# Sink attention and two mixtures on one core: split fp32r head pairs, and the first mixture in chunks of 2, 3, 3, 2, 2 tiles

## The chip, the core and the metric

The kernel runs on 1 core of one Trainium2 chip. The metric is the device time of one execution in microseconds (us), lower is better. Before the change three runs took 978.99, 979.12 and 980.77 us, so the median is 979.12 us.

## What is computed

Attention with 2 batches, 8 heads, 768 positions and head size 64, in which a query sees the first 4 keys (the sinks) and the 128 keys up to its own position. Its output is a matrix x of 1536 tokens by 512. A first mixture runs every token through all 4 experts (512 to 1024 to 512, with a relu between) and adds them up with gates. A second mixture sends each token to the one of 8 experts whose normalised embedding fits best.

```python
scores = np.where(keep, scale * q @ k.T, -1e9)
a = exp(scores - max); a = a / (sum(a) + 1e-09)
x = (a @ v), heads side by side                    # 1536 x 512
p = domain_probs / (domain_probs.sum(-1) + 1e-09)
x1 = sum over 4 experts of p[:, e] * (relu(x @ w1[e]) @ w2[e])
logits = normalised(x1) @ normalised(emb).T / tau
expert_idx = argmax(logits); gate_w = softmax(logits)[expert_idx]
out = gate_w * (relu(x1 @ w1b[expert_idx]) @ w2b[expert_idx])
```

## The kernel before

The 1536 tokens are 12 tiles of 128. Every engine runs through one list, `plan`, and picks from it its own part of each step, in the order of the list; semaphores join the engines. So the order in the list is the order on each of the five queues.

All products of the mixtures are made from split operands: a matrix is held as a high part and a low part of type fp32r, and the helper `three` (L1090) issues three matmuls, high by high, high by low and low by high. For this ScalarE makes the high parts (`hTh` at L704, weights at L690) and VectorE the low ones (`hTl` at L903, weights at L889). Of the first expert's weights GpSimd makes the low parts (L573).

Attention goes head by head with plain fp32 operands (96 heads in 12 tiles). `score` (L1139) multiplies q with two blocks of keys; VectorE scales and masks the scores (L836) and takes the maximum (L842), ScalarE takes the exponential with its sum (L669). `turn` (L1150) transposes the two blocks of weights on TensorE, ScalarE copies them out (L678), and `weigh` (L1172) multiplies them with v. `turn_sinks` and `weigh_sinks` (L1158, L1183) do the sinks four heads at a time. When the eight heads of a tile are done, VectorE divides by the sums (L863), and `turn_tile` (L1190) transposes the tile, which is then split into `xTh` and `xTl` (L683, L871).

The first three tiles of attention run alone. Then comes expert 0 of the first mixture in four chunks of three tiles (`up` 128x384 into hidden units, `down` 128x512 back), each beside the attention of the next three tiles. Then experts 1, 2 and 3 run, each over all four chunks, with no attention beside. So each expert's weights are loaded and split once: 8 pieces of 512 KB through a ring of three slots, `ring_a`. During the last expert each finished tile is stored, transposed (L1231) and multiplied with the embeddings (L1240).

After the last tile comes the routing: GpSimd makes eight constants (L583 to L596), VectorE ranks the tokens (from L933), TensorE counts and sorts by matmul. The second mixture takes slots of 128 tokens, gathers them, and loads an expert's weights when it changes. The change leaves it as it is.

Of the kernel before, what the change touches and what calls it, by code (L numbers as in the profile page):

```python
# [16 lines left out]
P = 128  # L17
KEEP = 3.0e38
MASKED = -1.0e9


def is_near(n_sink, window):

    return 1 <= window <= P + 1 and 0 <= n_sink <= 16


def sinks_beside(n_sink, window):
    return n_sink if is_near(n_sink, window) else 0
# [15 lines left out]
def gated_sink_attention_moe_moe(nc, n_sink, window, qT, kT, v, probs, w1a, w2a, emb, tau, w1b, w2b, out, x1):  # L44
# [10 lines left out]
    CT = 3  # L55
    C = CT * P
    NC = G // CT
    SLOTS = G + EB - 1
    HEADS = G * H
    RING_A = 3  # L60
    RING_B = 12
    PIECE = F
# [4 lines left out]

    near = is_near(n_sink, window)
    BESIDE = sinks_beside(n_sink, window)
    GH = H // 2  # L70
    NG = H // GH
    if near:
        key_blocks = [[j for j in (i - 1, i) if j >= 0] for i in range(NB)]
        beside = [BESIDE if i >= 2 else 0 for i in range(NB)]
        KV = 3
        pattern_of = [min(i, 2) for i in range(NB)]
    else:
        key_blocks = [list(range(NB)) for i in range(NB)]
        beside = [0] * NB
        KV = NB  # L80
        pattern_of = list(range(NB))
    cols_of = [P * len(key_blocks[i]) + beside[i] for i in range(NB)]
    wide = max(cols_of)
    SCORE_BANKS = -(-wide // 512)
    ROUNDS = -(-max(len(k) for k in key_blocks) // 4)
# [5 lines left out]
    TURN_LAG, WEIGH_LAG = (2, 4) if near else (1, 2)  # L91
    SB, PT = (4, 3) if near else (2, 2)
    EARLY = 5

    def first_use(g):

        b, i = divmod(g, NB)
        if near:
            return [(b, i)]
        return [(b, j) for j in range(NB)] if i == 0 else []  # L100

    def kv_slot(b, j):
        return (b * NB + j) % KV

    def kv_count(b, j):
        return (b * NB + j) // KV + 1

    def rounds_of(i):
        blocks = key_blocks[i]
        return [blocks[k:k + 4] for k in range(0, len(blocks), 4)]  # L110

    def has_sinks(g):
        return beside[g % NB] > 0

    def attention_order():
        late, done = [], 0
        for n in range(HEADS + WEIGH_LAG):
            if n < HEADS:  # L120
                g, h = divmod(n, H)
                if h == H // 2 and g >= 1 and g + 1 < G:
                    yield ("load_qkv", g + 1)
                if BESIDE and g % NB == 0 and h >= WEIGH_LAG:
                    each = -(-H // (H - WEIGH_LAG))
                    at = h - WEIGH_LAG
                    yield ("load_sink_values", g, range(at * each, min(H, (at + 1) * each)))
                yield ("score", g, h)
                yield ("tick", done)
            if 0 <= n - TURN_LAG < HEADS:  # L130
                g, h = divmod(n - TURN_LAG, H)
                for r in range(len(rounds_of(g % NB))):
                    yield ("turn", g, h, r)
                if h % GH == GH - 1 and has_sinks(g):
                    yield ("turn_sinks", g, h // GH)
                yield ("tick", done)
            if n >= WEIGH_LAG:
                g, h = divmod(n - WEIGH_LAG, H)
                for r in range(len(rounds_of(g % NB))):
                    yield ("weigh", g, h, r)  # L140
                if h % GH == GH - 1 and has_sinks(g):
                    yield ("weigh_sinks", g, h // GH)
                if h == H - 1:
                    yield ("finish_tile", g)
                    late.append((g, n + 2))
            if late and (late[0][1] == n or n == HEADS + WEIGH_LAG - 1):
                yield ("turn_tile", late.pop(0)[0])
                done += 1
            yield ("tick", done)

    def mixture_order(e, c):
        last_chunk = c == NC - 1
        for f in range(FT):
            yield ("up", e, c, f, 0)
            yield ("tick",)
            yield ("up", e, c, f, 1)
            if c == 0 and e and f % 2 == 0:
                yield ("split_a", e, W1P + f // 2)
            yield ("tick",)
        for t in range(CT):  # L160
            g = c * CT + t
            for part in range(FT):
                yield ("down", e, c, t, part)
                if e == EA - 1 and g and part == 3:
                    yield ("tile_out", g - 1)
                if e == EA - 1 and g > 1 and part == 0:
                    yield ("tile_logits", g - 2)
                if last_chunk and e + 1 < EA and part == 1 and t == 0:
                    yield ("split_a", e + 1, 0)
                if last_chunk and e + 1 < EA and part == 4:  # L170
                    yield ("split_a", e + 1, t + 1)
                yield ("tick",)
        if e == EA - 1 and last_chunk:
            yield ("norms", 0, G - 1)
            yield ("tile_logits", G - 2)
            yield ("tile_out", G - 1)
            yield ("norms", G - 1, G)
            yield ("tile_logits", G - 1)

    plan = []  # L180
# [9 lines left out]
    if near:  # L190
        k = 0
        while go_on_attending() < CT:
            if k == 6 * H:
                plan.append(("prepare",))
            if k % 9 == 4 and k // 9 < WP:
                plan.append(("split_a", 0, k // 9))
            k += 1
    else:
        while go_on_attending() is not None:
            pass  # L200
        plan.append(("prepare",))
        for k in range(WP):
            plan.append(("split_a", 0, k))
    mixture_steps = 2 * FT + CT * FT
    attention_steps = 3 * CT * H
    given = 0
    for c in range(NC):
        k = 0
        for step in mixture_order(0, c):
            if step[0] != "tick":  # L210
                plan.append(step)
                continue
            target = c * attention_steps + EARLY + -(-(k + 1) * attention_steps // mixture_steps)
            while given < target and c + 1 < NC:
                go_on_attending()
                given += 1
            if c + 1 == NC and k == 2:
                plan.append(("norm_embeddings",))
            if c + 1 == NC and k == 9:
                plan.append(("turn_embeddings",))  # L220
            k += 1
# [3 lines left out]
    for e in range(1, EA):  # L225
        for c in range(NC):
            plan += [step for step in mixture_order(e, c) if step[0] != "tick"]
# [28 lines left out]
    def tile_nth(e, g):  # L256
        return e * G + g + 1
# [1118 lines left out]
```

## Time and profile before

| | us |
|---|---|
| median of 3 runs | 979.12 |
| the profiled execution | 978.49 |
| its span | 976.8 |
| TensorE matmul busy | 930.0 |
| TensorE weight load busy | 801.0 |
| VectorE busy | 363.1 |
| ScalarE busy | 302.2 |
| GpSimd busy | 86.8 |

The profiled execution is 1.7 us longer than its span and 0.6 us below the median of the runs. A matmul's busy time runs from its start to its modelled end, and matmuls overlap; so its duration is not what it costs. What it costs is the distance from its start to the start of the next one, which the timeline shows. A "+ forms" group mixes shapes; below, groups are kept apart by shape.

### The profile page before, as it was taken

Reading aid. Unit: us, or ns where it says so; the run is one execution under the profiler, and the core shown is the slowest. Engines: PE = TensorE matmul, PEld = TensorE weight load, DVE = VectorE, ACT = ScalarE, POOL = GpSimd, SP = SyncE. Lnnn points to the kernel's source line nnn. Section 1 sums busy time; section 2 is a strip of 40 time slices with the busy share of each in tenths; the row PEclk is TensorE's granted clock in tenths of the full one; section 3 lists DMA queues with packets and bytes.
Section 4 is the critical chain, followed back from the end, with each engine's and each line's share of the span. In section 5 each row is a group of like instructions: output and inputs, shape, how many; then the busy total and the mean of one; then the engine's idle time right before and its main releaser. Section 6 shows DMA issues by size and latency. Waiting matters only on the chain. (4 is left out here: it accounts for less than half of the span.)

```text
span 976.8 us, 12447 instructions
## 1 busy us (share of the span) xinstructions
PE 930.0 (95%) x4760; PEld 801.0 (82%) x4760; DVE 363.1 (37%) x641; ACT 302.2 (31%) x643; POOL 86.8 (9%) x158
## 2 busy tenths in 40 slices
PE   6999999999999999999999999999996499999995
PEld 5877878878879889988998899899895378788884
DVE  3432434444433322213411133221122646856552
ACT  4532333333323211102310122221222435746451
POOL 7320001000000000000000000000000301121210
PEclk9999999999999999999999999999998699999999
DMA  5420011010000310002200003000000736929250
GB/s 176 138 90 1 34 34 34 34 41 26 33 1 1 114 59 1 1 1 85 88 1 1 0 5 104 22 19 26 22 11 32 264 146 235 337 67 354 60 202 23
DMA packets 30039, 71.34 MB, mean 73 GB/s; under 512 B 3575, under 2 KB 3591, under 8 KB 29968
## 3 DMA queue, kind: packets, MB, share of 16 engines
q1 hardware_dynamic: 22560, 55.07, 16.2%
q10 hardware_dynamic: 4320, 7.95, 2.4%
q0 software_dynamic: 3088, 7.40, 2.2%
q8 instruction: 41, 0.67, 0.3%
q14 instruction: 30, 0.25, 0.1%
HBM read 64.12 MB, written 7.08 MB: 73 GB/s over the span
## 5 line engine op out<-in xcount | busy, mean ns | idle before, releaser
L1091 PE MATMUL bank<-xTh,w1h 128*128 128x384 f32 x512 | 177.0, 346 | 1.5 <-DVE xTl L871 1.5
L1093 PE MATMUL bank<-xTh,w1l 128*128 128x384 f32 x512 | 172.3, 336 | 0.0
L1092 PE MATMUL bank<-xTl,w1h 128*128 128x384 f32 x512 | 172.2, 336 | 0.0
L1091 PE MATMUL bank<-w2h,hTh 128*128 128x512 f32 x384 | 159.3, 415 | 0.0
L704 ACT ACTIVATE hTh<-bank 128x384 fp32r<-128x384 f32 x128 | 62.8, 491 | 305.9 <-PE bank L1093 305.9
L1093 PE MATMUL bank<-w2h,hTl 128*128 128x512 f32 x384 | 151.5, 395 | 0.0
L1092 PE MATMUL bank<-w2l,hTh 128*128 128x512 f32 x384 | 151.4, 394 | 0.0
L903 DVE SCALAR_TENSOR_TENSOR hTl<-bank,hTh 128x384 fp32r<-128x384 f32 x128 | 71.3, 557 | 174.6 <-ACT hTh L704 174.6
L1091 PEld LDWEIGHTS bank<-xTh,w1h 128*128 128x128 f32 x512 | 96.8, 189 | 5.7 <-issue 2.8
L1092 PEld LDWEIGHTS bank<-xTl,w1h 128*128 128x128 f32 x512 | 97.0, 189 | 0.6
L1093 PEld LDWEIGHTS bank<-xTh,w1l 128*128 128x128 f32 x512 | 96.8, 189 | 0.0
L669 ACT ACTIVATE s_sb<-s_sb,negmax 128x260 f32<-128x260 f32 (+2 forms) x96 | 47.3, 493 | 155.9 <-DVE negmax L842 155.9
L917 DVE SCALAR_TENSOR_TENSOR acc<-bank,gates_a,acc 128x512 f32<-128x512 f32 x36 | 27.0, 751 | 173.7 <-PE bank L1093 173.7
L1093 PEld LDWEIGHTS bank<-w2h,hTl 128*128 128x128 f32 x384 | 72.0, 188 | 17.7
L1091 PEld LDWEIGHTS bank<-w2h,hTh 128*128 128x128 f32 x384 | 72.2, 188 | 17.4 <-issue 1.0
L1139 PE MATMUL bank<-k_sb,q_sb 64*128 64x128 f32 (+1 forms) x352 | 79.3, 354 | 4.7 <-DMA k_sb<-kT 4.3
L1092 PEld LDWEIGHTS bank<-w2l,hTh 128*128 128x128 f32 x384 | 72.2, 188 | 13.2
L1139 PEld LDWEIGHTS bank<-k_sb,q_sb 64*128 64x128 f32 x352 | 57.5, 230 | 23.0 <-issue 13.0
L836 DVE SCALAR_TENSOR_TENSOR s_sb<-bank,masks 128x260 f32<-128x260 f32 (+2 forms) x96 | 38.7, 403 | 96.4 <-PE bank L1139 96.4
L1172 PEld LDWEIGHTS bank<-v_sb,pt_sb 128*128 128x128 f32 x352 | 61.6, 232 | 2.6
L1172 PE MATMUL bank<-v_sb,pt_sb 128*128 128x64 f32 x352 | 59.5, 297 | 0.0
L1091 PE MATMUL bank<-w1h,xsTh 128*128 128x512 f32 x120 | 50.3, 419 | 2.9 <-DVE xsTl L1038 1.4
(166 smaller groups left out, 1114.1 us busy)
## 6 DMA issues: line engine op xcount, KB each, us to landing
ring_b<-w1b SPq DMA_DIRECT2D x32, 512.0 KB, 4.9
ring_b<-w2b SPq DMA_DIRECT2D x32, 512.0 KB, 8.5
ring_a<-w1a SPq DMA_DIRECT2D x16, 512.0 KB, 3.6
ring_a<-w2a SPq DMA_DIRECT2D x16, 512.0 KB, 3.6
x<-acc SPq DMA_DIRECT2D x12, 256.0 KB, 2.0
k_sb<-kT ACTq DMA_DIRECT2D x10, 264.0 KB, 3.0
q_sb<-qT ACTq DMA_DIRECT2D x10, 256.0 KB, 2.7
v_sb<-v ACTq DMA_DIRECT2D x10, 256.0 KB, 3.4
```

The source lines that it names most:

```text
L669: eng.activation(s, s, ACT.Exp, bias=negmax[:, g % 2, h:h + 1], scale=1.0, accum_out=expsum[:, g % 2, h:h + 1]).then_inc(exped, 1)
L704: eng.activation(hTh[:, f, :], bk[:, 0:C], ACT.Relu).then_inc(h_hi, 1)
L836: eng.scalar_tensor_tensor(out=s_sb[:, n % SB, lo:hi], in0=bk[:, 0:hi - lo], scalar=SCALE, in1=masks[:, at + lo:at + hi], op0=ALU.mult, op ...
L903: eng.scalar_tensor_tensor(out=hTl[:, f, :], in0=bk[:, 0:C], scalar=0.0, in1=hTh[:, f, :].bitcast(F32), op0=ALU.max, op1=ALU.subtract).the ...
L917: eng.scalar_tensor_tensor(out=acc[:, g, :], in0=bk[:, :], scalar=gates_a[:, g, e:e + 1], in1=acc[:, g, :], op0=ALU.mult, op1=ALU.add).the ...
L1091: eng.matmul(o, ah, bh, start=start, stop=False)
L1092: eng.matmul(o, ah, bl, start=False, stop=False)
L1093: return eng.matmul(o, al, bh, start=False, stop=stop)
L1139: last = eng.matmul(bk[:, at % 4 * P:at % 4 * P + m], q_sb[rows, g % 2, pair], k_sb[rows, kv_slot(b, j), h // 2, 0:m], start=True, stop=True)
L1172: last = eng.matmul(out_bank[:, h * DH:(h + 1) * DH], pt_sb[:, n % PT * ROUNDS + r, at * P:(at + 1) * P], v_sb[:, kv_slot(b, j), h * DH:(h ...
```

## The change

1. Attention goes by pairs of heads (48 units). q, k and v are split into fp32r parts. q comes twice, on partitions 0 to 63 and 64 to 127; the upper copy holds the low part, so that one matmul over 128 partitions gives (qh+ql) by kh, and a second one (qh+ql) by kl. Both blocks of keys and the sinks lie side by side: 260 columns.
2. The probabilities are divided by their sum ahead of the transposes, by GpSimd (`scale`), and split after them (ScalarE high, VectorE low). `weigh` uses v as the stationary operand and the turned probabilities of both heads (256 columns) as the moving one, three matmuls a block. Its output is already transposed, so `turn_tile` and `xt` go; `x_out` copies it into `xTh` and `xTl`.
3. VectorE's mask and maximum become one instruction with a running minimum. Four masks are made instead of three. One bank serves all transposes of probabilities, a `misc` bank the rest.
4. The chunks are 2, 3, 3, 2, 2 tiles. Each chunk goes through all four experts before the next one, forwards and backwards in turn, so that neighbouring chunks share an expert: weights are loaded and split 16 times instead of 4. Attention of the next chunk is spread over all four experts of a chunk.
5. Tiles of x1 are stored, transposed and multiplied with the embeddings chunk by chunk, by ScalarE's DMA queue; the logits are copied out of the bank by VectorE. The embeddings and gates are prepared ahead of everything, and GpSimd makes the routing constants after the first expert's weights.
6. The inputs q and k are laid out in pairs, twice over the partitions, on the host.

```diff
+    CHUNKS = [2, 3, 3, 2, 2] if is_near(n_sink, window) else [3, 3, 3, 3]
...
+    for c in range(NC):
+        experts = list(range(EA)) if c % 2 == 0 else list(range(EA))[::-1]
+        uses += [(c, e) for e in experts]
+    loads = [u for u in range(len(uses)) if u == 0 or uses[u][1] != uses[u - 1][1]]
...
-    TURN_LAG, WEIGH_LAG = (2, 4) if near else (1, 2)
-    SB, PT = (4, 3) if near else (2, 2)
+    SB = 2 if near else 1
+    TURN_LAG, WEIGH_LAG = (1, 2) if near else (0, 0)
...
+        for t in range(CHUNKS[c]):
             for part in range(FT):
+                yield ("down", u, t, part)
+                if last_of_chunk and t and part == 2:
+                    yield ("turn_x1", FIRST[c] + t - 1)
+                at = t * FT + part
+                if new_next and at % 4 == 1 and at // 4 < W1P:
+                    yield ("split_w", load_of[u + 1], at // 4)
...
+    plan = [("embeddings",), ("prepare",)]
...
+        if near and k % 7 == 6 and k // 7 < W1P:
+            plan.append(("split_w", 0, k // 7))
...
+            while given < ahead and given * total < ticks * ahead * 21 // 20:
                 go_on_attending()
...
+                    for h in range(2):
+                            eng.matmul(o, q_hl[:, head, :], k_h[:, head, lo:hi], start=True, stop=False)
+                            last = eng.matmul(o, q_hl[:, head, :], k_l[:, head, lo:hi], start=False, stop=True)
...
+                        last = three(eng, o, v_h[:, slot, pair_cols(p)], v_l[:, slot, pair_cols(p)],
+                                     pt_h[:, n % SB, r, both], pt_l[:, n % SB, r, both],
...
+                    eng.copy(pt_h[:, n % SB, r, 0:full], turn_bank[:, 0:full]).then_inc(pt_hi, 1)
...
+                    once.wait_ge(r_made, n + 1)
+                    eng.tensor_tensor(s, s, expsum[:, n % SB, :].unsqueeze(2).broadcast_to([P, 2, cols]),
+                                      ALU.mult).then_inc(scaled, 1)
...
+                            last = eng.tensor_tensor_reduce(
+                                out=s_sb[:, n % SB, h, lo:hi], in0=bk[:, 0:hi - lo], in1=masks[:, at + lo:at + hi],
+                                scale=-SCALE, scalar=3.0e38, op0=ALU.add, op1=ALU.min, accum_out=into[:, n % SB, h:h + 1])
...
+                    eng.dma_start(x1[g * P:(g + 1) * P, :], acc[:, t, :]).then_inc(stored[g], 16)
```

## Rows read from the trace of the kernel before

**Rows 1.** Stretches: start:end, length, busy by engine, PEclk, DMA share, GB/s.
```profile
0.00:78.10 78.10, 68.42 (x260) 55.44 (x260) 29.50 (x80) 33.97 (x100) 33.30 (x58) 1.00 0.39 126
...
91.30:290.00 198.70, 196.58 (x1148) 163.95 (x1148) 84.72 (x204) 68.12 (x222) 12.87 (x55) 1.00 0.09 29
290.00:745.80 455.80, 455.80 (x2344) 410.67 (x2343) 116.93 (x173) 90.81 (x167) 0.00 (x0) 1.00 0.10 31
745.80:770.50 24.70, 5.58 (x61) 4.53 (x59) 16.66 (x43) 7.25 (x10) 8.60 (x14) 0.59 0.36 125
```

**Rows 2.** Timeline (start, duration, what): TensorE in the first mixture, steady.
```profile
599.97 0.33 PE L1092 MATMUL bank<-xTl,w1h 128*128 128x384 f32 x1
600.15 0.33 PE L1093 MATMUL bank<-xTh,w1l 128*128 128x384 f32 x1
...
626.06 0.39 PE L1092 MATMUL bank<-w2l,hTh 128*128 128x512 f32 x1
626.29 0.40 PE L1093 MATMUL bank<-w2h,hTl 128*128 128x512 f32 x1
...
627.23 0.95 PE L1240 MATMUL bank<-enT,q_sb 128*128 128x8 f32 x8
```

**Rows 3.** Timeline: TensorE, attention inside the mixture, after 91 us.
```profile
98.51 0.71 PE L1139 MATMUL bank<-k_sb,q_sb 64*128 64x128 f32 x4
99.15 0.45 PE L1091 MATMUL bank<-xTh,w1h 128*128 128x384 f32 x1
99.43 0.34 PE L1092 MATMUL bank<-xTl,w1h 128*128 128x384 f32 x1
...
100.55 0.56 PE L1172 MATMUL bank<-v_sb,pt_sb 128*128 128x64 f32 x4
101.04 0.69 PE L1183 MATMUL bank<-sink_v,sink_t 16*128 16x256 f32 x2
```

**Rows 4.** Timeline: TensorE, attention alone, and the mixture's first matmuls.
```profile
42.98 1.23 PE L1139 MATMUL bank<-k_sb,q_sb 64*128 64x128 f32 x4
44.14 0.69 PE L1150 MATMUL bank<-ident,s_sb 128*128 128x128 f32 x2
...
78.56 0.52 PE L1092 MATMUL bank<-xTl,w1h 128*128 128x384 f32 x1
78.88 0.52 PE L1093 MATMUL bank<-xTh,w1l 128*128 128x384 f32 x1
...
91.60 0.34 PE L1093 MATMUL bank<-xTh,w1l 128*128 128x384 f32 x1
91.77 0.34 PE L1091 MATMUL bank<-xTh,w1h 128*128 128x384 f32 x1
```

**Rows 5.** Groups by shape: busy, mean ns; idle before and its releaser.
```profile
L836 DVE SCALAR_TENSOR_TENSOR s_sb<-bank,masks 128x260 f32<-128x260 f32 x64 | 27.3, 426 | 65.0 <-PE bank L1139 65.0
L889 DVE TENSOR_TENSOR w1l<-ring_a,w1h 128x1024 fp32r<-128x1024 f32 x12 | 14.4, 1220 | 1.4 <-ACT w1h L690 1.4
L871 DVE TENSOR_TENSOR xTl<-bank,xTh 128x512 fp32r<-128x512 f32 x12 | 8.3, 692 | 19.6 <-ACT xTh L683 19.6
L683 ACT CAST xTh<-bank 128x512 fp32r<-128x512 f32 x12 | 7.0, 586 | 14.6 <-PE bank L1190 14.6
L690 ACT CAST w1h<-ring_a 128x1024 fp32r<-128x1024 f32 x16 | 16.1, 1043 | 12.0 <-DMA ring_a<-w1a 12.0
L704 ACT ACTIVATE hTh<-bank 128x384 fp32r<-128x384 f32 x128 | 62.8, 491 | 305.9 <-PE bank L1093 305.9
L573 POOL TENSOR_TENSOR w1l<-ring_a,w1h 128x1024 fp32r<-128x1024 f32 x4 | 9.5, 2378 | 4.3 <-ACT w1h L690 4.3
```

**Rows 6.** DMA issues: form and count, KB each, median us to landing.
```profile
ring_a<-w1a SPq DMA_DIRECT2D x16, 512.0 KB, 3.6
...
acc<-emb POOLq DMA_DIRECT2D x1, 16.0 KB, 4.8
```

**Rows 7.** Timeline: VectorE's first step of the routing.
```profile
751.06 0.17 DVE L933 TENSOR_SCALAR r<-norm 128x12 f32<-128x12 f32 x1 [2.87 <-POOL row_no L596]
```

More of the change, by code:

```diff
@@ L112, in has_sinks @@
-    def has_sinks(g):
-        return beside[g % NB] > 0
-    def attention_order():
[L118 to L136, printed above, removed]
-            if n >= WEIGH_LAG:
[L138 to L149, printed above, removed]
@@ L188, in go_on_attending @@
         return None
[L190 to L206, printed above, removed]
-    for c in range(NC):
-        k = 0
-        for step in mixture_order(0, c):
+    k = 0
+    while (done := go_on_attending()) is not None:
+        if near and done == CHUNKS[0]:
+            break
+        if near and k % 7 == 6 and k // 7 < W1P:
+            plan.append(("split_w", 0, k // 7))
+        k += 1
+    for k in range(min(k // 7, W1P) if near else 0, W1P):
+        plan.append(("split_w", 0, k))
+    for c in range(NC):
+        mixture = [s for u in range(len(uses)) if uses[u][0] == c for s in mixture_order(u)]
+        total = sum(s[0] == "tick" for s in mixture)
+        ahead = 3 * PAIRS * CHUNKS[c + 1] if c + 1 < NC else 0
+        ticks = given = 0
+        for step in mixture:
             if step[0] != "tick":
@@ new lines, in gated_sink_attention_moe_moe @@
+        xTh = [sb(f"xTh{k}", [P, KT, CMAX], F32R, first if near else ctx) for k in range(XB)]
+        xTl = [sb(f"xTl{k}", [P, KT, CMAX], F32R, first if near else ctx) for k in range(XB)]
+        raw_qk = sb("raw_qk", [P, RAWS, 2, 2, P], F32, where)
+        raw_v = sb("raw_v", [P, D], F32, where)
+        q_hl = sb("q_hl", [P, H, P], F32R, where)
+        k_h = sb("k_h", [P, H, KW], F32R, where)
+        k_l = sb("k_l", [P, H, KW], F32R, where)
+        v_h = sb("v_h", [P, VV, D], F32R, where)
@@ L1165, in pe_program @@
[L1165 to L1176 removed]
+                    n, rounds = g * PAIRS + p, rounds_of(i)
@@ new lines, in pe_program @@
+                    _, g, half = step
+                    once.wait_ge(sink_lo, half_turn_nth["turn_sinks", g, half])
+                    once.wait_ge(vs_lo, g // NB + 1)
+                    for p in (2 * half, 2 * half + 1):
+                        last = eng.matmul(out_bank[:, p % 2 * 2 * P:(p % 2 + 1) * 2 * P], v_s[:, p, :],
+                                          sink_t[:, :].unsqueeze(1).broadcast_to([96, 2, P]), start=False, stop=p % 2 == 1)
+                    last.then_inc(weighed_s, 1)
```

1147 lines of the change are left out of this document (636 added, 511 removed).

## The prediction, made before the changed kernel ran

> **What bounds the kernel now.** I read the busy times by stretch first. From 290.0 to 745.8 us TensorE is busy for all of its 455.8 us, while VectorE is busy for 117 and ScalarE for 91 [rows 1]. From 91.3 to 290.0, where attention runs inside the mixture, it is idle for 2.1 of 198.7 us. The one large hole is the routing, 745.8 to 770.5, with 5.6 us busy. The second mixture after it is not touched. So up to 745.8 the time is TensorE's own work, and I need its cost per matmul. That is not the duration in the rows but the distance between starts: 0.173 us for 384 columns (599.97 to 600.15, to the rounding of the rows), 0.2335 for 512 (0.23), and about 0.11 for a matmul of 8 columns (eight, the last of which lasts 0.26, in 0.95) [rows 2]. The last is the floor that loading 128 columns of weights sets.
>
> Attention is dearer. Its four passes of a head's scores in fp32 take 0.64 us from 98.51 to the next kind of matmul at 99.15, and the mixture's first matmul behind an attention step takes 0.28 instead of 0.173 [rows 3]. One thing the busy shares hide: before 91 us everything takes twice as long. The same score step takes 1.16 us at 42.98, and the 384-column matmul 0.32 at 78.56, and 0.17 from 91.60 on [rows 4]. The table of stretches gives a clock of 1.00 for 0 to 78.1 [rows 1], but by these distances TensorE was at its 1.2 GHz level there, and at 2.4 GHz from 91.3 on.
>
> The stage from 78.1 (first `up`) to 745.8 can be added up. `up`: 1536 x 0.173 = 265.7. `down`: 1152 x 0.2335 = 269.0. x1's transposes and logits: 48 + 96 matmuls at 0.10 = 14. The 13.2 us at the lower clock cost half of their length, 6.6. What is left of 667.7 is 112.4 us for the 68 heads whose scores were not yet made: 1.65 us a head, 3.3 a pair, switching included.
>
> **Part 1, attention by pairs.** A pair's scores: 4 matmuls of 260 columns instead of 8 passes. Fp32r with 256 columns is in no row. From both sides: not below the floor of 0.11, not above the 0.173 of 384 columns. I take 0.118, since 384 and 512 lie on a line of 0.47 ns a column that meets 0.113 at 256, and 384's price in proportion is 0.116. Scores: 4 x 0.12 = 0.48 (before 8 x 0.11 and a 0.2 gap each). Transposes: 4 x 0.11 = 0.44, unchanged. `weigh`: 6 x 0.118 = 0.71 instead of 8 x 0.11. `turn_tile`'s share of 0.11 goes. Sinks: half a transpose and one 256-column matmul, 0.17. That is 1.8. Three switches a pair instead of six, at about 0.11 on the mixture's side and as much behind the scores, add 0.5: 2.3 us a pair against 3.3. The tiles at the start of the second batch have fewer keys: 4 pairs at 1.3 and 4 at 2.1.
>
> **Part 2, the chunks.** The columns of `up` stay the same in sum. Two of the five chunks have 384 columns (768 matmuls, 132.9 us), three have 256 (1152 matmuls at 0.1165 = 134.2): 267 us against 265.7. `down` is the same. So chunks of two cost next to nothing if 256 columns cost 0.118, and that is the weakest number here.
>
> **Part 3, weights 16 times.** 12 more loads are 96 more pieces. ScalarE's part of one is 1.04 us, VectorE's 1.22 [rows 5]: 100 and 117 us more, 50 MB more to read. None of it is on TensorE. In a two-tile chunk one expert takes TensorE 11.2 us of `up` and 11.2 of `down`, and in the first chunk attention of three tiles lies beside, 12 pairs over four experts: 4 x 22.4 + 12 x 2.3 = 117 us. VectorE has there 24 pieces (29 us; the first 8 are GpSimd's), 32 low parts of h at about 0.42 (13), 8 tiles of 512 columns at 0.7 (6) and, a pair, two masked minima at 0.43, `pt_l` at 0.69 and some 1.3 of small ones (34): 82 us, 70%. ScalarE: 32 x 1.04 + 32 x 0.37 + 12 x 3.3 = 85 us, 73% [rows 5]. Both hold, but their queues are strict, so some waits must show. The four w1 pieces of the next expert can only be split in the 11.2 us of `down`. Three lie in the ring; the fourth's DMA starts when the first slot is free, some 3 us in, lands 3.6 us later [rows 6], and is split by 9.1 us. About 2 us are to spare in each of 9 such changes. Also, SP issues q and k, v and weight pieces in one order, each behind a wait for a split; a late split holds the loads behind it. And one bank now serves all `turn` steps: a pair's `turn` waits for the low part of the pair before, and the `up` or `down` behind it on TensorE waits too. In the mixture a pair has some 9 us for that, against a loop of 4.4 (part 4), so alone it costs nothing there. I take 8 us of stalls for all this, between 0 and 35.
>
> **Part 4, the start.** Before, the mixture starts at 78.1 after three tiles of attention. Now it waits for two, but the embeddings and gates stand ahead of them on every queue. The embedding's DMA lands 4.8 us after its issue [rows 6], then come a square, a table load and a square root, three steps of VectorE, four transposes and a copy, and the gates: first scores at about 11.5 us. From there the step is set by a loop over engines, not by one: `turn` of a pair (1.15 us for four transposes at 1.2 GHz), `pt_h` 0.59, `pt_l` 0.69, sum and reciprocal 0.45, GpSimd's scaling of 520 columns at 2.32 ns (2378 ns for 1024) 1.2, five semaphores 0.3: 4.4 us a pair [rows 4, 5]. With one block of keys it is 2.8. The eight pairs and the lag of the next tile take 33 us, filling 4, the last `x_out` 1.6. Between them GpSimd makes four w1 low parts at 2.38 us in line with its scalings, about 1.5 us each on the loop: 6 us. Together 56 us. Bounds: 46 if the queues overlap the splits, 70 if loop and splits add up wholly. I expect TensorE to be at 1.2 GHz until some 13 us after the first `up`, as before [rows 4].
>
> **Part 5, x1 and routing.** Storing, transposes and logits move with the chunks, at the same 14 us. ScalarE now issues 12 DMAs at 0.4 us, hidden by its slack. In the routing VectorE waited 2.87 us for GpSimd's constants [rows 7]; those are made early now. In turn x1's last copy waits for the square, which writes the same buffer (0.5 us), and VectorE copies the last logits (0.3), and the square root needs a table again, beside the last tile. It starts some 1 us earlier; bounds -3 to +2.
>
> **The sum.** Mixture 267 + 269; attention 8 tiles x 4 x 2.3 + 5.2 + 8.4 = 87, less 2 for steps already done at the start of `up`: 85; x1 14; lower clock 6.6; stalls 8: 649.6 us behind a start at 56: 705.6 instead of 745.8. That is 40.2 less, with the routing 41.2: a span of 935.6, an execution of 937.3. The median lies 0.6 above the profiled execution: 938 us.
>
> **Rivals.**
> A (stalls at the expert changes). The fourth piece comes too late when VectorE or ScalarE is behind with attention, and every `up` waits. With a landing of 4.8 us [rows 6] and one attention step ahead of it, each of the 9 changes costs 2 to 4 us and the bank waits in chunk 1 as much again: 35 us of stalls, 965 us. For it: 70% load on two strict queues. Against: in 91.3 to 290 such queues left TensorE 2.1 us idle, at 43% and 34% load.
> B (GpSimd and VectorE get in each other's way). GpSimd now scales 48 times for 1.2 us beside VectorE's splits, each with two operands in SBUF. In the trace of before, GpSimd's splits ran only up to 60 us and VectorE's came from 315 us on, so they never met. If each scaling waits half a split, 0.6 us, the loop at the start grows by 6 us, and GpSimd's steps inside the mixture hold up some turns: 950 us. The Trainium skill states this rule (SBUF — State Buffer, Who interferes with whom): a VectorE instruction with two SBUF inputs and a GpSimd one that reads SBUF share a read port, and whichever starts first keeps the other waiting.
> C (256 columns are not cheaper). A matmul might cost 0.173 us at 256 columns too, because the weight load or the switch of weights holds it. Then `up` costs 1152 x 0.056 = 64.5 us more and some 220 of `weigh` 12 more: 1014 us, slower. It decides from 0.147 us a matmul on, where 1372 x 0.03 = 41 us eat the gain. Against it: matmuls of 8 to 128 columns start 0.11 apart, so the load is not the limit above that. The Trainium skill (TensorE: Matmul & The Clock Gate, Back-to-back issue gap) gives N / 2.4 + 2.5 ns, 109 ns for 256 columns; by that the time would be about 10 us lower. For 512 it says 216, where the trace has 233.
> D (the clock rises while attention is alone). Its matmuls are fp32r with 256 columns now, of the kind that raised it at 91 us. Then 6.6 us and some of the start go: 928 us.
>
> **Chances.** The forecast (926 to 952) 0.58; A 0.17; B 0.07; D, or a shorter start, 0.10; C or another stall that costs over 41 us 0.08. Slower is 0.08 (C alone 0.05), no change 0.02, faster 0.90; 0.2% is about what a measurement of this kernel can tell. The range takes in D, B and most of A, so 915 to 972.
>
> **What would show it.** Distances of 0.115 to 0.12 us between 256-column `up` matmuls; the first `up` at 46 to 70 us, with the idle time before `turn` put down to GpSimd's scaling; no wait above 1 us of `up` for `w1l`; the last `down` near 706; VectorE and ScalarE near 70% busy in the first chunk. I am wrong if 256 columns cost over 0.13, or TensorE is idle for more than 20 us between the first `up` and the routing.

## The result and the profile after

The changed kernel takes 930.21 us (median of 4 runs, 928.70 to 932.28) where the kernel before takes 979.88 us: 0.9495 of it, with a 95% interval of 0.9472 to 0.9517. The forecast was 938, in a range of 915 to 972. The profiled execution has a span of 930.6 us. Its page begins:

```profile
PE 847.8 (91%) x4848; PEld 753.7 (81%) x4848; DVE 524.6 (56%) x973; ACT 446.6 (48%) x889; POOL 191.1 (21%) x227
...
PEclk9779999999999999999999999999995799999999
...
ring_a<-w1a SPq DMA_DIRECT2D x64, 512.0 KB, 3.5
```

The table of stretches, with the columns of [rows 1], cut at the first `up` (60.4), near the end of the first chunk (185), ahead of the last stall (546), at the last `down` (697) and behind the routing:

```profile
0.00:60.40 60.40, 25.25 (x108) 21.77 (x109) 30.34 (x98) 35.41 (x96) 40.91 (x61) 0.80 0.42 134
60.40:185.00 124.60, 115.48 (x760) 105.40 (x761) 85.86 (x177) 70.95 (x166) 46.19 (x56) 0.97 0.49 157
185.00:546.00 361.00, 360.86 (x2067) 331.22 (x2066) 199.37 (x399) 168.86 (x370) 62.70 (x72) 1.00 0.34 110
546.00:697.00 151.00, 147.96 (x956) 135.04 (x955) 79.98 (x123) 64.89 (x113) 3.51 (x6) 0.99 0.40 129
697.00:721.00 24.00, 5.43 (x56) 3.99 (x54) 16.44 (x44) 7.26 (x10) 6.52 (x6) 0.60 0.37 130
721.00:930.60 209.60, 192.83 (x908) 156.28 (x908) 112.58 (x135) 99.25 (x134) 31.26 (x28) 0.96 0.51 183
```

TensorE bounds the mixture as before: idle for 0.14 us of 361 in the middle, though VectorE's load there went from 26% (117 of 455.8 us) to 55%. What is new is the idle time at both ends of the mixture: 9.1 us between 60.4 and 185, and 3.0 behind 546. Set beside before, by stage:

| | before | after |
|---|---|---|
| first scores | 4.3 | 13.5 |
| first `up` | 78.1 | 60.4 |
| first `up` to last `down` | 667.0 | 636.5 |
| to the second mixture's first matmul (routing) | 25.4 | 24.1 |
| second mixture | 206.3 | 209.5 |

17.7 us came from the earlier start and 30.5 from the shorter mixture; the routing gave 1.3, and the second mixture took 3.2 back.

The granted clock of the first stretch, 0.80, is too high: up to 29 us the record shows 1.00, but matmuls of 256 columns started 0.21 us apart there (27.08 to 27.30), so TensorE was at its 1.2 GHz level, as in [rows 4].

The groups of TensorE by shape, with the columns of [rows 5]:

```profile
L1243 PE MATMUL bank<-xTh,w1h 128*128 128x256 f32 x384 | 112.1, 292 | 14.3 <-DVE w1l L1040 9.2 <-DVE xTl L1031 3.9 <-DVE hTl L1045 1.2
...
L1243 PE MATMUL bank<-xTh,w1h 128*128 128x384 f32 x256 | 86.8, 339 | 0.0
```

All of `up`'s waiting lies at 256 columns, so in the two-tile chunks, and most of it is for `w1l`, the next expert's low part. (The 3.9 us for `xTl` are the wait before the first `up`.) The last of the four `w1` pieces is asked for at step 13 of `down`, counted from 0. A two-tile chunk has 16 such steps and a three-tile chunk 24, so only the two-tile ones have little time left after it. The timeline of TensorE (start, duration, what) gives the distances, answering to [rows 2] and [rows 3]:

```profile
262.24 0.28 PE L1301 MATMUL bank<-k_h,q_hl 128*128 128x256 f32 x1
262.36 0.28 PE L1302 MATMUL bank<-k_l,q_hl 128*128 128x256 f32 x1
262.48 0.28 PE L1301 MATMUL bank<-k_h,q_hl 128*128 128x256 f32 x1
262.60 0.28 PE L1302 MATMUL bank<-k_l,q_hl 128*128 128x256 f32 x1
262.71 0.39 PE L1243 MATMUL bank<-w2h,hTh 128*128 128x512 f32 x1
...
265.82 0.38 PE L1311 MATMUL bank<-ident,s_sb 128*128 128x128 f32 x2
265.96 0.42 PE L1243 MATMUL bank<-xTh,w1h 128*128 128x384 f32 x1
266.22 0.33 PE L1244 MATMUL bank<-xTl,w1h 128*128 128x384 f32 x1
...
270.23 0.28 PE L1243 MATMUL bank<-pt_h,v_h 128*128 128x256 f32 x1
270.35 0.28 PE L1244 MATMUL bank<-pt_l,v_h 128*128 128x256 f32 x1
270.47 0.28 PE L1245 MATMUL bank<-pt_h,v_l 128*128 128x256 f32 x1
270.58 0.34 PE L1243 MATMUL bank<-xTh,w1h 128*128 128x384 f32 x1
```

A matmul of 256 columns starts 0.12 us after the last one (262.24 to 262.71 for four, 270.23 to 270.58 for three), and behind it the mixture goes on at once: 0.11 us after the last, no switch. Only behind the transposes (265.96 to 266.22, 0.26 instead of 0.173) is one left.

Where `up` waits, the timelines of TensorE, ScalarE and VectorE around the largest wait read:

```profile
120.33 0.40 PE L1245 MATMUL bank<-w2h,hTl 128*128 128x512 f32 x1
124.14 0.38 PE L1243 MATMUL bank<-xTh,w1h 128*128 128x256 f32 x1 [3.41 <-DVE w1l L1040]
...
126.90 0.41 PE L1244 MATMUL bank<-xTl,w1h 128*128 128x256 f32 x1
127.11 0.41 PE L1245 MATMUL bank<-xTh,w1l 128*128 128x256 f32 x1
```
```profile
117.76 0.40 ACT L777 CAST k_h<-raw_qk 128x256 fp32r<-128x256 f32 x1
120.73 0.51 ACT L803 ACTIVATE s_sb<-s_sb,negmax 128x260 f32<-128x260 f32 x1 [2.56 <-DVE negmax L1001]
...
121.73 1.03 ACT L834 CAST w1h<-ring_a 128x1024 fp32r<-128x1024 f32 x1
```
```profile
119.44 0.72 DVE L983 TENSOR_TENSOR q_hl<-raw_qk,q_hl 64x256 fp32r<-64x256 f32 x1
120.19 0.43 DVE L1001 CUSTOM_DVE_ANT_0 s_sb<-bank,masks 128x260 f32<-128x260 f32 x1
...
122.86 1.23 DVE L1040 TENSOR_TENSOR w1l<-ring_a,w1h 128x1024 fp32r<-128x1024 f32 x1 [1.88 <-ACT w1h L834]
```

And the weight pieces' loads in the stretch from 106 to 125 us, by tile (durations of an issue, then first and last start):

```profile
L526 SPq DMA_DIRECT2D ring_a<-w1a x3: 328/328/328, 106.4 to 111.0; - x3
```

The fourth `w1` piece was issued at 111.0 and, at 3.5 us to landing, lay in the ring from about 114.5 on. Its cast began at 121.73. ScalarE stood idle for 2.56 us before that, in front of an attention exponential that waited for VectorE's minima. These stood on VectorE behind the third piece's low part (117.25), `xTl` (118.67) and `q_hl`. So not the DMA but the order on two strict queues made `up` wait. The same pattern stands at 157.30, with 2.85 us (piece issued at 144.4, cast at 154.89), and at 551.25, with 2.92 us (issued at 541.4, cast at 548.84). After the first and the last of the three, TensorE ran at its 1.2 GHz level for a while: 0.21 us between matmuls of 256 columns (126.90 to 127.11) instead of 0.12. The stretches show its extent, in the two last lines; the two first are from the start:

```profile
32.80:53.20 20.40, 13.62 (x57) 12.14 (x57) 12.98 (x37) 13.22 (x37) 13.54 (x11) 0.50 0.39 119
...
56.70:63.40 6.70, 3.00 (x14) 3.03 (x15) 4.32 (x10) 2.13 (x7) 4.37 (x4) 0.50 0.47 141
...
124.90:128.20 3.30, 3.30 (x18) 3.29 (x18) 1.20 (x3) 1.38 (x4) 0.00 (x0) 0.50 0.44 160
551.70:555.00 3.30, 3.30 (x18) 3.30 (x17) 0.58 (x2) 1.05 (x2) 0.00 (x0) 0.50 0.54 161
```

At the start, the views of GpSimd and of VectorE show a second thing:

```profile
12.60 0.72 POOL L655 TENSOR_TENSOR k_l<-raw_qk,k_h 128x256 fp32r<-128x256 f32 x1
...
30.62 1.26 POOL L669 TENSOR_TENSOR v_s<-raw_vs,v_s 32x512 fp32r<-32x512 f32 x1
31.95 0.73 POOL L655 TENSOR_TENSOR k_l<-raw_qk,k_h 128x256 fp32r<-128x256 f32 x1
...
33.50 2.35 POOL L693 TENSOR_TENSOR w1l<-ring_a,w1h 128x1024 fp32r<-128x1024 f32 x1 [0.81 <-ACT w1h L834]
35.80 1.23 POOL L677 TENSOR_TENSOR s_sb<-s_sb,expsum 128x512 f32<-128x512 f32 x1
```
```profile
16.90 0.42 DVE L983 TENSOR_TENSOR q_hl<-raw_qk,q_hl 64x256 fp32r<-64x256 f32 x1 [0.99 <-ACT q_hl L773]
...
22.90 1.88 DVE L1025 TENSOR_SCALAR expsum<-expsum 128x2 f32<-128x2 f32 x1
...
33.69 2.43 DVE L983 TENSOR_TENSOR q_hl<-raw_qk,q_hl 64x256 fp32r<-64x256 f32 x1 [0.55 <-ACT q_hl L773]
```

The same VectorE step that takes 0.42 us at 16.90 takes 2.43 at 33.69, and ends (36.12) some 0.3 us after GpSimd's split (35.85). This is the kind of meeting that rival B names. Two small steps (L1025, two elements a partition) met other splits of GpSimd: 1.88 us at 22.90 and 1.39 at 57.89, instead of 0.16. With the 2.0 us at 33.69 that is 5.0 us on VectorE's queue before the first `up`.

The waits of TensorE from 0 to 60 us (total, times, longest) blame GpSimd's scaling most:

```profile
PE bank L1311 <- POOL s_sb L677: 12.8, 8, 3.3
PE bank L1301 <- POOL k_l L655: 8.9, 4, 4.3
PE bank L1278 <- DVE acc L965: 8.6, 1, 8.6
```

### The profile page after: what moved, and what is told of

It is laid out like the page before. It is cut to its first block and busy times, and to the rows that moved or that the text cites. A ratio compares the mean times of both kernels' runs of the same rounds, so it can differ in the third digit from the quotient of the medians.

```text
span 930.6 us, 13533 instructions
## 1 busy us (share of the span) xinstructions
PE 847.8 (91%) x4848; PEld 753.7 (81%) x4848; DVE 524.6 (56%) x973; ACT 446.6 (48%) x889; POOL 191.1 (21%) x227
## 5 line engine op out<-in xcount | busy, mean ns | idle before, releaser
L1243 PE MATMUL bank<-xTh,w1h 128*128 128x256 f32 (+1 forms) x640 | 198.8, 311 | 14.3 <-DVE w1l L1040 9.2
L1245 PE MATMUL bank<-xTh,w1l 128*128 128x256 f32 (+1 forms) x640 | 195.9, 306 | 0.0
L1244 PE MATMUL bank<-xTl,w1h 128*128 128x256 f32 (+1 forms) x640 | 195.9, 306 | 0.0
L1243 PEld LDWEIGHTS bank<-xTh,w1h 128*128 128x128 f32 x640 | 123.0, 192 | 17.1 <-DVE w1l L1040 11.0
L1045 DVE SCALAR_TENSOR_TENSOR hTl<-bank,hTh 128x256 fp32r<-128x256 f32 (+1 forms) x160 | 75.6, 475 | 94.7 <-ACT hTh L840 93.9
L840 ACT ACTIVATE hTh<-bank 128x256 fp32r<-128x256 f32 (+1 forms) x160 | 67.7, 426 | 127.6 <-PE bank L1245 124.7
L677 POOL TENSOR_TENSOR s_sb<-s_sb,expsum 128x520 f32<-128x520 f32 (+2 forms) x48 | 52.1, 1085 | 310.3 <-DVE expsum L1026 310.3
L1040 DVE TENSOR_TENSOR w1l<-ring_a,w1h 128x1024 fp32r<-128x1024 f32 x60 | 73.8, 1237 | 29.7 <-ACT w1h L834 29.3
L1040 DVE TENSOR_TENSOR w2l<-ring_a,w2h 128x1024 fp32r<-128x1024 f32 x60 | 73.9, 1232 | 27.9 <-ACT w2h L834 27.9
L834 ACT CAST w1h<-ring_a 128x1024 fp32r<-128x1024 f32 x64 | 65.8, 1045 | 11.8 <-DMA ring_a<-w1a 11.6
L834 ACT CAST w2h<-ring_a 128x1024 fp32r<-128x1024 f32 x64 | 66.5, 1039 | 0.0
```

What stands on the lines that cost most here:

```text
L677: eng.tensor_tensor(s, s, expsum[:, n % SB, :].unsqueeze(2).broadcast_to([P, 2, cols]), ALU.mult).then_inc(scaled, 1)
L834: eng.copy(split_of(k)[0], ring_a_piece(l, k)).then_inc(w_hi, 1)
L840: eng.activation(hTh[:, f, 0:cols], moe_bank[moe_no["up", u, f] % 3][:, 0:cols], ACT.Relu).then_inc(h_hi, 1)
L1040: eng.tensor_tensor(lo, ring_a_piece(l, k), hi.bitcast(F32), ALU.subtract).then_inc(w_lo, 1)
L1045: eng.scalar_tensor_tensor(out=hTl[:, f, 0:cols], in0=moe_bank[moe_no["up", u, f] % 3][:, 0:cols], scalar=0.0, in1=hTh[:, f, 0:cols].bitca ...
L1243: eng.matmul(o, ah, bh, start=start, stop=False)
```

## The experiments

Three questions stood: which part of the change brings the gain; whether the stalls come from the queues' order or from the loading of weights; and what sets the start. All ratios are to the kernel before, with 95% intervals.

**The change without its chunk sizes.** Four chunks of three tiles, as before. The rest of the change stays: each chunk still goes through all four experts, with attention spread over them, and the weights are loaded 13 times.

```
-    CHUNKS = [2, 3, 3, 2, 2] if is_near(n_sink, window) else [3, 3, 3, 3]
+    CHUNKS = [3, 3, 3, 3] if is_near(n_sink, window) else [3, 3, 3, 3]
```

> The changed kernel with chunks of 3, 3, 3, 3 tiles, everything else the same. My theory: most of the gain is cheaper attention on TensorE (about 1.9 us a pair instead of 3.3), and the earlier start is worth little. Then: the first up at about 79 us instead of 60.4 (four more pairs at 4.5 us), four pairs fewer inside the mixture (-8), no waits of up for w1l (-9, and -3 of lower clock), 768 matmuls of 256 columns fewer that cost 0.0045 us above proportion (-4): 926 to 936 us, within 1% of the changed kernel. The rival, that the earlier start is the gain: the start falls back to 78 us as before, and the time to 950 us or more.

920.89 us, 0.9404 (0.9370 to 0.9437): 9.3 us faster than the changed kernel, and better than my theory's 926. The first `up` comes at 81.2 us, 20.8 later, but from there to the last `down` it is 608.5 us instead of 636.5. Of these 28.0, by rows: `up` at 1536 x 0.173 = 265.7 instead of 768 x 0.173 + 1152 x 0.1205 = 271.7 (6.0), no gap of TensorE over 1 us instead of 13.7 us of them, 5.6 us at the lower clock, all behind the first `up`, instead of 9.8, half of which is lost (2), and four pairs of attention fewer there, at 1.7 us each (7): 29. The profiled executions differ by 12.1 us: 7.2 by these two, and 5.4 in the second mixture (204.1 instead of 209.5), which neither kernel changes. There the record shows 9.6 us at the lower clock instead of 15.1, which is half of the 5.4; the other half stays open.

Against the kernel before, this stage is 58.5 us shorter (667.0 to 608.5). After 265.7 for `up`, 265 for `down`, 14 for x1 and 2.8 of lower clock, 61 us are left for 36 pairs, 1.7 each, where 34 pairs took 112.4. So 51 of the 58.5 us are attention's. The gain comes from the pairs and not from the chunk sizes: chunks of two cost more than they bring. At the start the pairs bring little, as three tiles alone now end at 81.2 us instead of 78.1. The new order of the experts, which this run keeps, was not tested apart.

**Weights loaded once.** Only the first expert's weights are loaded and split, and every chunk and expert uses them, so the weights of the other three experts are left out.

```
-    loads = [u for u in range(len(uses)) if u == 0 or uses[u][1] != uses[u - 1][1]]
+    loads = [0]
```

> The weights of the first mixture are loaded and split once, for expert 0, and all four experts use them (this leaves out the other three experts' weights, so it does the same matmuls on other data). It takes away 15 of 16 loads: 120 pieces of 512 KB, 120 casts on ScalarE, 120 subtractions on VectorE. My theory: reloading costs only the three waits of up for w1l (9.2 us) and the lower clock behind them (3.4 us), with the smaller waits of up for hTl (2.7): 914 to 920 us. The rival, that 16 loads slow the whole stage through the queues of VectorE and ScalarE and the DMA: 905 us or less.

The stage from first `up` to last `down` took 622.4 us, 14.1 less. One gap of 1.8 us is left of 13.7, and 6 us at the lower clock instead of 9.8: together that makes 14. The whole took 931.18 us, 0.9495 (0.9460 to 0.9530), outside both expectations: the other values send the tokens into 16 slots of the second mixture instead of 15, and it takes 222.8 us instead of 209.5. By the stage, all that loading 16 times costs TensorE is the stalls.

**The next expert's splits asked for earlier.**

```
-                if new_next and at % 4 == 1 and at // 4 < W1P:
-                    yield ("split_w", load_of[u + 1], at // 4)
+                if new_next and at % 3 == 1 and at // 3 < W1P:
+                    yield ("split_w", load_of[u + 1], at // 3)
```

> In down, the four w1 pieces of the next expert are split at parts 1, 4, 7, 10 instead of 1, 5, 9, 13. My theory: the last piece waits behind an attention step's exponentials in ScalarE's queue, not for its DMA; four parts more ahead let it pass, the three waits for w1l (9.2 us) and the dips of the clock go: 916 to 922 us. The rival, that the fourth piece's DMA or the ring of three is what is late: the waits stay or ScalarE now stands waiting for the piece with attention behind it, 928 us or more.

919.94 us, 0.9386 (0.9353 to 0.9418), as expected. The stage takes 627.9 us, 8.6 less. TensorE's waits after 62 us, first of the changed kernel, then of this one:

```profile
PE bank L1243 <- DVE w1l L1040: 9.2, 3, 3.4
PE bank L1243 <- DVE hTl L1045: 2.7, 2, 1.5
```
```profile
PE bank L1243 <- DVE hTl L1045: 3.5, 3, 1.5
PE bank L1311 <- POOL s_sb L677: 1.8, 2, 1.3
...
PE bank L1243 <- DVE w1l L1040: 0.3, 1, 0.3
```

The waits for `w1l` went from 9.2 us to 0.3, and the two stretches of lower clock behind them went too. Behind the first `up` the lower clock lasted 6.1 us here instead of 3.0. The pieces, the ring and the DMAs are the same; what is another is the place of the splits in the order, and with it the time at which the ring's slots come free.

**Chunks of two throughout, without and with the earlier splits.** `CHUNKS = [2, 2, 2, 2, 2, 2]`; the second run has the edit above too.

> As the changed kernel, with six chunks of two tiles instead of 2, 3, 3, 2, 2. The price of 256 columns in the up matmuls (0.1205 us apart) gives 2304 x 0.1205 = 277.6 us instead of 768 x 0.173 + 1152 x 0.1205 = 271.7: 6 us more. Three more loads of an expert. If the stalls come from the order of attention's steps and weight splits on ScalarE's and VectorE's queues, they should not grow, since no chunk has more than eight pairs of attention beside its four experts (the first one of the changed kernel has twelve): 932 to 938 us. If instead each change of an expert in a two-tile chunk costs something by itself (DMA, the ring of three), 15 of them instead of 9 give another 5 to 10 us: 940 to 947 us. The start should be the same, 60.4 us.

> Six chunks of two tiles, and the next expert's up weights split every third step of the down. With the splits every fourth step this took 954.8 us: between first up and last down TensorE stood still for 30.5 us in gaps over 1 us, in the same three places of each of the five chunks that have attention beside them, and nowhere in the sixth, whose weights change as often; 17.1 us ran at the lower clock. If the stalls come from the last w1 piece standing behind attention's steps on ScalarE's and VectorE's queues, asking for it three steps earlier takes away most of them: waits of up for w1l fall from 22 us to 6 or less, the lower clock with them, and the time to 925 to 932 us. If the limit is the ring of three pieces or its DMA, the splits wait as before and the time stays above 945 us.

The first took 954.79 us, 0.9749 (0.9732 to 0.9766), above both of its expectations: I was wrong that fewer pairs in a chunk would keep the stalls down. The stage takes 661.9 us, 25.4 more than in the changed kernel: `up` 6, gaps over 1 us 30.5 instead of 13.7, and behind the gaps 17.1 us at the lower clock instead of 6.8, half of which is lost. The largest gap stands in the same place of each of the five chunks that have attention beside them (3.31 us at 115.6, 231.3, 458.5 and 575.5; 3.70 at 341.7). Two smaller ones follow in the first four of them. In the fifth they don't, where attention's last scores are made at 589.7, and there is none in the sixth chunk, which changes its weights as often but has no attention. With the earlier splits it takes 921.60 us, 0.9398 (0.9380 to 0.9416), less than I expected: the waits for `w1l` go from 22.4 us to none, the stage to 629.2, 32.7 less. Earlier splits free the ring earlier too, so this run alone doesn't tell the queue from the ring. The pieces of the changed kernel do: at 3.5 us to landing, the late ones had lain in the ring for some 7, 7 and 4 us when their casts began. The sixth chunk without a gap agrees.

**One sort of TensorE's work taken away.** On top of the earlier splits, `weigh` leaves out both products with a low part, so the output is less exact.

```
-                        last = three(eng, o, v_h[:, slot, pair_cols(p)], v_l[:, slot, pair_cols(p)],
-                                     pt_h[:, n % SB, r, both], pt_l[:, n % SB, r, both],
...
+                        last = eng.matmul(o, v_h[:, slot, pair_cols(p)], pt_h[:, n % SB, r, both],
...
```

> The changed kernel with the earlier splits (919.9 us), where the weighing of v leaves out the two products with a low part: one matmul of 256 columns a block of keys instead of three, so the output is less exact. That takes four matmuls from each of the pairs that lie beside the mixture. If TensorE's own work sets the time there, 38 pairs x 4 x 0.12 = 18 us go, nearly all of it: 628 us from first up to last down become 610, and the time 900 to 904 us. The start changes by less than 1 us, since its loop waits for other engines. If attention's steps are held by the queues of VectorE and ScalarE and TensorE only fills in, 5 us or less go: 915 us or more.

909.14 us, 0.9278 (0.9257 to 0.9299). The stage went from 627.9 to 610.8 us, 17.1 of the 18 that the price of 0.12 us gives. The total fell by only 10.8, less than I expected: the second mixture took 212.3 us instead of 208.9, and the profiled execution of the run compared with lies 3.6 us above its median. For the stage the answer is clear: with the stalls gone, TensorE's own work is what attention costs there.

**The first expert's low parts on VectorE.** GpSimd's splits of the first expert, four of `w1` before the first `up` and four of `w2` behind it, move to VectorE: in the chunks of the change, and in chunks of three.

```
...
-                    eng.tensor_tensor(lo, ring_a_piece(l, k), hi.bitcast(F32), ALU.subtract).then_inc(w_lo0, 1)
                     if k == WP - 1:
...
+                elif kind == "split_w" and step[1] == 0:
...
+                    eng.tensor_tensor(lo, ring_a_piece(l, k), hi.bitcast(F32), ALU.subtract).then_inc(w_lo0, 1)
```

> The low parts of the first expert's weights (8 pieces) are made by VectorE instead of GpSimd. My theory: at the start GpSimd's 2.4 us for a piece stand in line with the scaling and hold VectorE's q low part too (2.43 instead of 0.42 us at 33.7), together some 1.5 to 3 us for each of four pieces; VectorE needs 1.22 us. First up at 53 to 56 us instead of 60.4: 923 to 927 us. The rival, that the loop of the start is set by VectorE and ScalarE: the first up stays within 2 us, 929 to 933 us.

> Four chunks of three tiles (920.9 us), and the first expert's four w1 low parts on VectorE instead of GpSimd. With chunks of 2, 3, 3, 2, 2 that moved the first up by 0.8 us and the time by nothing. Over the longer start I expect the same: first up at 79 to 81 us, 919 to 921 us. If GpSimd's long splits are what makes VectorE's q_hl last 2.5 us, and that sets the loop, four such cases go: first up at 75 to 77, 915 to 917 us.

930.38 us, 0.9489 (0.9451 to 0.9528), with the first `up` at 59.6: the rival's forecast came in. This doesn't show that GpSimd's splits cost the start nothing. VectorE now makes the four of them that lie before the first `up`, 4.9 us on its own queue, in place of the 5.0 us for which they had held it. The step of 2.4 us is gone (`q_hl` takes 1.15 at most before the first `up`), but VectorE's own split now meets GpSimd's scaling:

```profile
43.26 1.23 DVE L1034 TENSOR_TENSOR w1l<-ring_a,w1h 128x1024 fp32r<-128x1024 f32 x1
43.29 2.09 POOL L677 TENSOR_TENSOR s_sb<-s_sb,expsum 128x512 f32<-128x512 f32 x1 [2.75 <-DVE expsum L1022]
```

In chunks of three: 919.66 us, 0.9391 (0.9368 to 0.9414), first `up` at 78.2 instead of 81.2. That is 3 us of the start, between my two expectations, and 1.2 in the time, which the intervals don't tell from nothing.

**The scaling on VectorE.** VectorE multiplies the scores by the reciprocal, GpSimd no longer does; in the chunks of the change, in chunks of three, with the earlier splits, and with the earlier splits and the first expert's low parts on VectorE.

```
-                    once.wait_ge(r_made, n + 1)
-                    eng.tensor_tensor(s, s, expsum[:, n % SB, :].unsqueeze(2).broadcast_to([P, 2, cols]),
-                                      ALU.mult).then_inc(scaled, 1)
...
-                    eng.reciprocal(es, es).then_inc(r_made, 1)
+                    linked(eng.reciprocal(es, es))
+                    eng.tensor_tensor(s, s, es.unsqueeze(2).broadcast_to([P, 2, cols]), ALU.mult).then_inc(scaled, 1)
```

> As the changed kernel, but VectorE multiplies the scores by the reciprocal (520 columns a pair) where GpSimd did. My theory is that GpSimd's step, 1.05 us alone and about 2 us when VectorE works in SBUF beside it, is a term of the loop that sets the start: in the changed kernel TensorE waited 12.8 us for it in eight waits before the first up. VectorE should take about 0.65 us for the same 520 columns (512 columns take it 0.69), so each pair of the start gets 0.6 to 0.9 us shorter: first up at 53 to 56 us instead of 60.4, first two minima unchanged. Inside the mixture VectorE gets 31 us more, which may bring one or two more stalls: 924 to 928 us in all. The rival, that the loop is set elsewhere (VectorE's own queue), gives a first up at 59 us or later, and 930 us or more, since VectorE's queue only gets longer.

> Four chunks of three tiles, as in the run that took 920.9 us, and the scaling by VectorE. If GpSimd's scaling is a term of the loop at the start, twelve pairs get 0.6 to 0.9 us shorter each: first up at 71 to 75 us instead of 81.2, and the time 911 to 915 us, since a three-tile chunk leaves VectorE room. If the loop is set elsewhere: 921 us or more.

> The chunks of the changed kernel, the next expert's up weights split every third step of the down instead of every fourth (that alone gave 919.9 us), and the scaling by VectorE. If both gains are real and independent: 914 to 917 us, first up at 53 to 56, less than 8 us of TensorE waits over 1 us between first up and last down. If VectorE's longer queue brings the stalls back: 920 to 925 us.

> Chunks of 2, 3, 3, 2, 2 with the earlier splits and the scaling by VectorE (929.3 us, first up at 66.3), and now the first expert's w1 low parts by VectorE too, so that GpSimd is left with k's and v's low parts only. In the run with the scaling moved alone, GpSimd's split of w1 started as VectorE ended its scaling, and VectorE's q_hl behind it took 2.5 us instead of 0.42. If that meeting made the start longer, it goes here: first up at 56 to 60 us and 919 to 923 us. If the start is longer because VectorE's queue is simply too full, 38 us of work in some 46, the first up stays at 64 us or later and the time at 927 us or more.

All four are slower than their fellows with GpSimd's scaling: 944.03 (0.9637, 0.9611 to 0.9663) against 930.21, 927.43 (0.9476, 0.9458 to 0.9495) against 920.89, 929.31 (0.9492, 0.9472 to 0.9511; above both of its expectations) and 927.23 (0.9456, 0.9437 to 0.9475) against 919.94. My theory fell: the wait that the profile puts down to GpSimd's scaling was not what set the loop. In the first of the four the longer queue also made the waits for `w1l` longer, 14.3 us instead of 9.2. The first `up` moved from 60.4 to 66.2 us, and to 64.6 where GpSimd has no large split left. VectorE's timeline in the first of the four:

```profile
46.28 0.69 DVE L1026 TENSOR_TENSOR s_sb<-s_sb,expsum 128x512 f32<-128x512 f32 x1
47.01 2.48 DVE L980 TENSOR_TENSOR q_hl<-raw_qk,q_hl 64x256 fp32r<-64x256 f32 x1
49.51 0.42 DVE L998 CUSTOM_DVE_ANT_0 s_sb<-bank,masks 128x256 f32<-128x256 f32 x1
...
51.64 0.69 DVE L1010 TENSOR_TENSOR pt_l<-bank,pt_h 128x512 fp32r<-128x512 f32 x1 [1.34 <-ACT pt_h L808]
```

Behind the multiplication stand the next pair's `q_hl` and its minima, and without them there are no exponentials and no `pt_h`. One round in the changed kernel reads: minima 41.25, exponentials 41.78, `pt_h` 42.90, `pt_l` 43.52, `q_hl` 44.76, minima again 45.91. So the loop runs through the queues of VectorE and ScalarE. GpSimd's scaling lay beside it (44.56, while VectorE went on with `q_hl`), and the transposes behind it were done by 46.8, when ScalarE's exponentials still held `pt_h` back until 47.44.

The multiplication puts 0.7 us into this loop, which over eight pairs would be 5.6 of the 5.8 us by which the start grew. But it did not come as 0.7 us a pair: 1.8 us more from one pair's `turn` to the next (47.03 to 53.38 against 45.66 to 50.22) stand at the `q_hl` of 2.48 us beside GpSimd's split. In the last run no `q_hl` takes over 0.84 us, though VectorE makes the four splits too, and 1.6 of the 5.8 us came back. How the 5.8 divide is not shown.

The four fastest versions with the full output beat both kernels and lie together: 919.66, 919.94, 920.89 and 921.60 us.

## Why the prediction was right, and which steps missed

The direction, the bound and the size were right; several terms were off, in both directions. That the total is only 8 us off is in part luck: attention was 18 us too dear, and against it stand stalls 5.7 us too cheap, a start 4.4 us too early and a second mixture taken as unchanged that took 3.2 us more. Stage from first `up` to last `down`: 649.6 forecast, 636.5 measured.

- **The price of 256 columns** (0.118, said to be the weakest number, and 0.1165 in the sum): 0.119 to 0.1205 in unbroken stretches of `up`, so with 0.1205 `up` took 271.7 us instead of 267. `down` started every 0.230 us instead of 0.2335, 265 instead of 269, which evens it out. Rival C, that they cost as much as 384, is excluded. The gap that the Trainium skill gives for isolated matmuls (TensorE: Matmul & The Clock Gate, Back-to-back issue gap) is 109 ns for 256 columns; the trace has 120, and the trace decides.
- **A pair at 2.3 us** was too dear, and this is the largest miss in time. What is left of 636.5 after 271.7, 265, 14 for x1, 5 of lower clock and 13.7 of gaps is 67 us for some 40 pairs, 1.7 each instead of 2.1 on average (85 us). The term that failed is the 0.5 us for three switches: behind the scores and `weigh` of a pair there is none, only behind the transposes one of 0.09. I had carried it over from the fp32 steps before [rows 3]. Without it the sum of part 1 gives 1.7 us on average too.
- **Stalls of 8 us, limited by the DMA of the fourth piece**: the size was 13.7 us from start to start (11.9 of them waits), within the bounds, but the step that named the limit failed. The pieces had landed some 7, 7 and 4 us before their casts. What was late were the casts and low parts, behind attention's steps. Part 3's sum of the load of the two engines (VectorE 70%, ScalarE 73%) said nothing on it: the mean was 69% and 57% (60.4 to 185 us), and a single pair's chain in front of the last split did the damage. This was rival A's mechanism, at three changes instead of nine.
- **The stalls' second cost** was not in the sum: 3.4 us at the lower clock behind each of the two largest, half of it lost. With the 3 us behind the first `up` that makes 5 us of lower clock instead of 6.6: the right size from other places. TensorE was at 2.4 GHz again 3 us after the first `up` (63.5 us), not 13. Rival D, a rise while attention is alone, is seen only for moments: the granted clock was 1.00 from 53.3 to 56.6 and 0.50 from 32.8 to 53.2 and from 56.7 on. It gave back nearly nothing.
- **The start at 56**: 60.4. The first scores came 2 us later than forecast (13.5): TensorE waited 4.3 us for GpSimd's `k_l`, which stood behind the masks on GpSimd and began at 12.60. The loop of 4.4 us a pair was well met (turns at 37.1, 41.0, 45.7, 50.2 and 55.1 us), but through another chain than I wrote: not through GpSimd's scaling, whose 1 us lies beside VectorE's `q_hl`, but through the queues of VectorE and ScalarE. What part 4 left out lies before it, between the turns at 28.5 and 37.1: GpSimd's low parts of v and of the sinks (1.28, 0.43 and 1.26 us from 28.80) stood ahead of `k_l` at 31.95, and TensorE waited 3.1 us for it. The 6 us for GpSimd's splits can't be read from a run, as VectorE makes them wherever GpSimd does not. In the trace they cost partly as I wrote (the scaling at 35.80 stood behind the split of 33.50), and partly through the 5.0 us for which they held VectorE.
- **Rival B** happens, but mostly between other steps than it names: at the start GpSimd's splits hold VectorE's small steps, 2 us at 33.69. The time is not 950. What the meetings cost by themselves is not shown, since the runs without them put other work on VectorE. The sentence on the shared read port (the Trainium skill, SBUF — State Buffer, Who interferes with whom) agrees with this trace: 0.42 us became 2.43, and in the experiment GpSimd's scaling became 2.09 instead of 1.04.
- **The chunks** at next to nothing: in the matmuls they cost 6 us, and with the stalls and their clock more than the earlier start gives. The sum had all these terms and never set them against four chunks of three.
- **Part 5**: the routing took 24.1 us instead of 25.4, forecast 1 less. VectorE's wait of 2.87 us [rows 7] is gone.

## What to carry to other kernels

Count fp32 passes against wide fp32r products of split parts: four matmuls of 260 columns for eight passes, and steps that no longer switch, took some 1.6 us off a pair that cost 3.3. When weights are exchanged during the mixture, ask not whether an engine has time on average, but what stands in its queue in front of the last piece, and move that piece ahead: two lines gave 10 us, and in chunks of two 33. And before a step is moved off the engine that the profile names as releaser, look at what the engine that takes it has to do next: the wait named GpSimd, and relieving GpSimd made the start longer.

## What the runs showed of the hardware

- A VectorE step with two SBUF operands can take six times as long beside a long GpSimd one: 0.42 us became 2.43 beside a split of 2.35 us. A tensor_scalar on two elements a partition, with one operand, went from 0.16 to 1.88 us beside another split (22.40 to 24.75). In the run that leaves GpSimd neither the first expert's splits nor the scaling, the longest `q_hl` before 75 us was 0.84.
- A stall of 3.8 us ahead of the first chunk's second expert (120.3) and one of 3.3 (547.9) were each followed by 3.4 us at a granted clock of 0.50, so these two stalls cost half as much again. A gap of 3.25 us at 154.05 in the same execution was not followed by one. Behind the first `up` the granted clock stayed at 0.50 for 3.0 us in the changed kernel, for 5.6 in chunks of three and for 6.1 with the earlier splits.
- Distances of fp32r matmuls of 128 rows at 2.4 GHz: 0.12 us at 256 columns, 0.173 at 384, 0.230 at 512. From 384 to 256 it falls by 0.053 us, from 512 to 384 by 0.057, so they are close to a line, which meets the 0.11 of the narrowest ones just under 256 columns.
